# Second expert product by seven block products, with the weight sums made and stored during a plain first token block

## The diff under test

The tokens are now the outer loop: four blocks of 512 and one of 256, and each block goes through 16 stages (four for each expert, 256 hidden features each). So every block loads and splits all weights anew: `w1` on ScalarE and VectorE, `w2` likewise; GpSimd's split is gone. The gate now multiplies h rather than the result, so that all experts add up in the same PSUM banks.

In the second product a stage's h (tokens by hidden features) and its `w2` (hidden by output features) are cut into 2 by 2 blocks. Blocks after the first make seven products of sums of such blocks (`PRODUCTS`) in place of eight plain ones, with matmuls of 256 columns; VectorE makes the sums of h (`S1` to `S4`), and at the end of a block joins the seven results (`combine`). The sums of weights (`T1` to `T4`) are made once, in the first block, which does the plain product; they are split and stored to DRAM (`keep_sums`), and the later blocks load them from there. The first product has one PSUM bank where it had two.

The core of the diff:

```diff
-    UNIT = 384
-    UNITS = N // UNIT
-    TILES = UNIT // P
+    UNIT = 512
     KC = DM // P
-    RAW = 4
-    EARLY = 4
-    STEPS = E * UNITS
+    HD = DM // 2
+    STAGES_OF_EXPERT = STAGES // E
+    token_blocks = [(at, min(UNIT, N - at)) for at in range(0, N, UNIT)]
+    BLOCKS = len(token_blocks)
+    STEPS = BLOCKS * STAGES
...
+        A11, S3, A12, A22, S1, S2, S4, A21 = range(8)
+        B12, B11, B22, B21, T1, T2, T3, T4, ZERO = range(9)
+        BLOCKS_A = 7
+        sums_d = nc.dram_tensor("sums_d", (STAGES, P, 2, 4 * HD), F32, kind="Internal").ap()
...
-        UP_BANK = (4, 5)
-        FIRST_UP_BANK = 3
+        UP_BANK = 3
+        PRODUCTS = ((1, A11, B11), (2, A12, B21), (7, S3, T3), (4, A22, T4), (5, S1, T1), (6, S2, T2), (3, S4, B22))
+        FIRST_PART = 4
...
+            def load_w1(s):
+                wait(sp, up_done, 2 * (s - 1))
+                sp.dma_start(w1_raw[s % 2][:, :, :], w1[s % STAGES]).then_inc(w1_loaded[s % 2], 16)
+            def load_w2(s):
+                r = s % 2
+                wait(sp, product_done, products(s - 2) if s >= 2 else 0)
+                if s == 1:
+                    sp.wait_ge(x_done[LAST], PAIRS)
+                if plain(s - 2) and s >= 2:
+                    sp.wait_ge(sums_kept, 32 * (s - 1))
+                sp.dma_start(w2_raw[r][:, 0:4, :], w2[s % STAGES]).then_inc(w2_loaded[r], 16)
+                if not plain(s):
+                    sp.wait_ge(sums_kept, 32 * (s % STAGES + 1))
+                    for n, t in enumerate((w2_hi, w2_lo)):
+                        sp.dma_start(t[r][:, T1:T1 + 4, :].rearrange("p n d -> p (n d)").bitcast(F32),
+                                     sums_d[s % STAGES, :, n, :]).then_inc(sums_loaded[r], 16)
+            def keep_sums(s):
+                r = s % 2
+                sp.wait_ge(sums_ready, s + 1)
+                for n, t in enumerate((w2_hi, w2_lo)):
+                    sp.dma_start(sums_d[s, :, n, :],
+                                 t[r][:, T1:T1 + 4, :].rearrange("p n d -> p (n d)").bitcast(F32)).then_inc(sums_kept, 16)
...
+            for s in range(STEPS):
+                b, i = s // STAGES, s % STAGES
+                if s > 0:
+                    if s + 1 < STEPS:
+                        load_w1(s + 1)
+                    load_w2(s)
+                if plain(s):
+                    keep_sums(s)
+                if i == 2 and b + 1 < BLOCKS:
+                    load_gates(b + 1)
+                if i == 1 and b > 0:
+                    store_block(b - 1)
...
-                nc.gpsimd.tensor_scalar(w_hi[g][:, :, :], w_raw[:, g % RAW, :, :], 1.0, 1.0, ALU.mult,
-                                        ALU.mult).then_inc(w_hi_done, 1)
-                pool.wait_ge(w_hi_done, n + 1)
-                nc.gpsimd.tensor_tensor(w_lo[g][:, :, :], w_raw[:, g % RAW, :, :], w_hi[g][:, :, :].bitcast(F32),
-                                        ALU.subtract).then_inc(w_ready, 1)
+                nc.gpsimd.memset(w2_hi[r][:, ZERO, :].bitcast(F32), 0.0).then_inc(zeros_ready, 1)
...
+            def sums_hi_of(s):
+                r = s % 2
+                act.wait_ge(w2_summed, 4 * (s + 1))
+                nc.scalar.copy(w2_hi[r][:, T1:ZERO, :], w2_raw[r][:, T1:, :]).then_inc(sums_hi_done, 1)
...
+            w1_hi_of(1)
+            for s in range(STEPS):
+                b, begins = s // STAGES, s > 0 and s % STAGES == 0
+                h_hi_of(s, 0)
+                if s > 0 and s + 1 < STEPS:
+                    w1_hi_of(s + 1)
+                if begins and b > 1:
+                    keep_p1(b - 1)
+                w2_hi_of(s)
+                if plain(s):
+                    sums_hi_of(s)
+                h_hi_of(s, 1)
+                if not plain(s):
+                    h_hi_of(s, 2)
+                if begins and b == 1:
+                    for t in range(UNIT // P):
+                        plain_output(t)
...
+            def w2_sums(s):
+                raw = w2_raw[s % 2]
+                dve.wait_ge(w2_loaded[s % 2], 16 * (s // 2 + 1))
+                if s >= 2:
+                    dve.wait_ge(sums_kept, 32 * (s - 1))
+                nc.vector.tensor_tensor(raw[:, T1, :], raw[:, B12, :], raw[:, B11, :], ALU.subtract).then_inc(w2_summed, 1)
+                nc.vector.tensor_tensor(raw[:, T3, :], raw[:, B22, :], raw[:, B12, :], ALU.subtract).then_inc(w2_summed, 1)
+                dve.wait_ge(w2_summed, 4 * s + 1)
+                nc.vector.tensor_tensor(raw[:, T2, :], raw[:, B22, :], raw[:, T1, :], ALU.subtract).then_inc(w2_summed, 1)
+                dve.wait_ge(w2_summed, 4 * s + 3)
+                nc.vector.tensor_tensor(raw[:, T4, :], raw[:, T2, :], raw[:, B21, :], ALU.subtract).then_inc(w2_summed, 1)
+            def sums_lo_of(s):
+                r = s % 2
+                dve.wait_ge(sums_hi_done, s + 1)
+                nc.vector.tensor_tensor(w2_lo[r][:, T1:, :], w2_raw[r][:, T1:, :], w2_hi[r][:, T1:ZERO, :].bitcast(F32),
+                                        ALU.subtract).then_inc(sums_ready, 1)
...
+                dve.wait_ge(up_done, 2 * s + g + 1)
+                nc.vector.scalar_tensor_tensor(dst, banks[:, UP_BANK, 0:size].rearrange("p (n t) -> p n t", n=2), 0.0,
+                                               gate[b % 2][:, e, 0:size].rearrange("p (n t) -> p n t", n=2),
+                                               ALU.max, ALU.mult).then_inc(h_out, 1)
...
+                    nc.vector.tensor_tensor(a[S3], a[A11], a[A21], ALU.subtract).then_inc(h_summed, 1)
+                else:
+                    dve.wait_ge(h_out, 2 * s + 2)
+                    dve.wait_ge(h_summed, made + 1)
+                    nc.vector.tensor_tensor(a[S2], a[A22], a[S3], ALU.subtract).then_inc(h_summed, 1)
+                    nc.vector.tensor_tensor(a[S1], a[A21], a[A22], ALU.add).then_inc(h_summed, 1)
+                    dve.wait_ge(h_summed, made + 2)
+                    nc.vector.tensor_tensor(a[S4], a[A12], a[S2], ALU.subtract).then_inc(h_summed, 1)
...
+            w1_lo_of(1)
+            h_lo_of(0, 0)
+            w2_sums(0)
+            w2_lo_of(0)
+            for s in range(STEPS):
+                b, i = s // STAGES, s % STAGES
+                if plain(s):
+                    if s > 0:
+                        hidden(s, 0)
+                        h_lo_of(s, 0)
+                        w1_lo_of(s + 1)
+                        w2_sums(s)
+                    hidden(s, 1)
+                    if s > 0:
+                        w2_lo_of(s)
+                    h_lo_of(s, 1)
+                    sums_lo_of(s)
+                else:
+                    hidden(s, 0)
+                    h_sums(s, 0)
+                    if s + 1 < STEPS:
+                        w1_lo_of(s + 1)
+                    if i == 0 and b > 1:
+                        combine(b - 1, (0,))
...
                     else:
+                        w2_lo_of(s)
+                    hidden(s, 1)
+                    h_sums(s, 1)
+                    for part in range(3):
+                        h_lo_of(s, part)
+                    if i == 0 and b > 1:
+                        w2_lo_of(s)
+                        combine(b - 1, range(1, OUTS))
+            combine(BLOCKS - 1, range(OUTS))
...
+            def up(s, g):
+                if g == 0:
+                    pe.wait_ge(w1_ready, s + 1)
+                    if s % STAGES == 0:
+                        at, size = token_blocks[s // STAGES]
+                        pe.wait_ge(x_ready, PER_BATCH * ((at + size - 1) // S + 1))
+                wait(pe, h_out, 2 * s + g)
                 for c in range(KC):
-                    last = up_part(n % UNITS, g, c, UP_BANK[g % 2])
+                    last = up_part(s, g, c)
                 last.then_inc(up_done, 1)
-            def down(n, g):
-                pe.wait_ge(h_lo_ready, GROUPS * n + g + 1)
-                for t in range(TILES):
-                    if g == 0:
-                        wait(pe, tile_added, TILES * (n - 1) + t + 1)
-                    rows = slice(t * P, (t + 1) * P)
-                    for i, (a, b) in enumerate(((h_lo, w_hi), (h_hi, w_lo), (h_hi, w_hi))):
-                        last = nc.tensor.matmul(banks[:, t, :], a[g % 2][:, rows], b[g][:, 1, :],
-                                                start=g == 0 and i == 0, stop=g == GROUPS - 1 and i == 2)
-                    last.then_inc(down_done, 1)
...
+                for n, (p, a, w) in enumerate(PRODUCTS[first:end]):
+                    pe.wait_ge(h_ready, 3 * s - STAGES + (1 if a < A12 else 2 if a < S1 else 3))
+                    if i == 0 and b == 1:
+                        wait(pe, plain_out, PLAIN_BANK.index(P_BANK[p]) + 1 if P_BANK[p] in PLAIN_BANK else 0)
+                    elif i == 0:
+                        if p == 1:
+                            pe.wait_ge(p1_out, b - 1)
+                        else:
+                            pe.wait_ge(p_out, OUTS * (b - 2) + READ_BY[p])
```

(255 more changed lines are left out.)

171 lines of the change are left out of this document (105 added, 66 removed).

## The computation

```python
attn_out = softmax(masked(q @ k.T / sqrt(64))) @ v      # 4 x 8 x 576 x 64
x = attn_out.transpose(0, 2, 1, 3).reshape(2304, 512)
p = domain_probs / (domain_probs.sum(-1, keepdims=True) + 1e-09)
for e in range(4):                                       # w1[e]: 512 x 1024, w2[e]: 1024 x 512
    h = np.maximum(x @ w1[e], 0.0)
    out += p[:, e:e + 1] * (h @ w2[e])
```

## Where the time went without the edit

| quantity | value |
|---|---|
| median of 3 runs | 1034.43 us (1033.4 to 1034.48) |
| profiled execution: time / span | 1033.05 us / 1031.3 us |
| TensorE busy (matmuls) | 1000.4 us, 97% |
| VectorE busy | 331.5 us, 32% |
| ScalarE busy | 272.7 us, 26% |
| GpSimd busy | 269.9 us, 26% |
| bytes moved by DMA | 37.62 MB, 36 GB/s over the span |
| granted TensorE clock | 1.00 of full speed |

### Its profile

One profiled execution on the slowest core, in us unless ns is written; L12 is line 12 of the kernel. 1 busy time (PEld: TensorE's weight loads), 2 busy tenths in 40 slices (PEclk: granted clock), 3 DMA queues, 4 the chain that ended last, 5 costly groups with the idle time before them and its releaser, 6 DMA issues.

```text
span 1031.3 us, 13778 instructions
## 1 busy us (share of the span) xinstructions
PE 1000.4 (97%) x5580; PEld 891.4 (86%) x5580; DVE 331.5 (32%) x629; ACT 272.7 (26%) x723; POOL 269.9 (26%) x261
## 2 busy tenths in 40 slices
PE   7999999979999999999999999999999999999998
PEld 6777777779999999999999999999999999999997
DVE  6788877761222112221222122221222122212221
ACT  6888888841111111111111111111111111111110
POOL 6677777766000004600000064000000820000000
PEclk9999999999999999999999999999999999999999
DMA  3222222413000001300000022000000200000000
GB/s 100 76 75 74 76 75 75 129 62 106 1 1 1 1 1 55 109 1 1 1 1 1 1 82 83 1 1 1 1 1 1 82 1 31 31 1 31 31 31 31
DMA packets 30846, 37.62 MB, mean 36 GB/s; under 512 B 22208, under 2 KB 22208, under 8 KB 30784
## 3 DMA queue, kind: packets, MB, share of 16 engines
q1 hardware_dynamic: 30784, 36.74, 11.6%
HBM read 32.02 MB, written 4.72 MB: 36 GB/s over the span
## 4 chain that ended last, share of the span: by engine, by line
PE 89%; ACT 6%; DVE 3%; issue 1%; POOL 1%; POOLq 0%; DVEq 0%
PE banks L651 39%; PE banks L732 39%; PE banks L612 3%; PE banks L633 3%; ACT probs L362 2%; PE banks L593 2%; ACT pT_hi L368 2%; PE banks L595 1%; DVE neg_max L448 1%; ACT x_moved L374 1%; DVE pT_lo L462 1%; PE banks L645 1%; DVE x_sum L472 1%; PE banks L667 1%; POOL w_lo L326 0%
## 5 line engine op out<-in xcount | busy, mean ns | idle before, releaser
L732 PE MATMUL banks<-w_hi,h 128*128 128x512 f32 x1152 | 389.7, 392 | 0.0
L487 DVE SCALAR_TENSOR_TENSOR h<-banks,h 128x384 fp32r<-128x384 f32 x192 | 107.1, 558 | 644.3 <-ACT h L386 644.2
L386 ACT ACTIVATE h<-banks 128x384 fp32r<-128x384 f32 x192 | 94.5, 492 | 706.0 <-PE banks L651 706.0
L651 PE MATMUL banks<-x_lo,w_hi 128*128 128x384 f32 x768 | 259.0, 337 | 3.7 <-POOL w_lo L326 2.9
L651 PE MATMUL banks<-x_hi,w_hi 128*128 128x384 f32 x768 | 259.1, 337 | 0.0
L651 PE MATMUL banks<-x_hi,w_lo 128*128 128x384 f32 x768 | 258.0, 336 | 0.0
L732 PEld LDWEIGHTS banks<-w_hi,h 128*128 128x128 f32 x1152 | 216.2, 188 | 40.3
L732 PE MATMUL banks<-w_lo,h 128*128 128x512 f32 x576 | 227.5, 395 | 0.0
L323 POOL TENSOR_SCALAR w_hi<-w_raw 128x1024 fp32r<-128x1024 f32 x32 | 33.6, 1050 | 499.7 <-PE banks L732 499.7
L651 PEld LDWEIGHTS banks<-x_lo,w_hi 128*128 128x128 f32 x768 | 144.3, 188 | 12.7 <-POOL w_lo L326 3.3
L651 PEld LDWEIGHTS banks<-x_hi,w_lo 128*128 128x128 f32 x768 | 144.2, 188 | 8.3
(11 more groups left out here) (61 smaller groups left out, 629.8 us busy)
## 6 DMA issues: line engine op xcount, KB each, us to landing
w_raw<-w SPq DMA_DIRECT2D x32, 512.0 KB, 3.4
qk_raw<-qk SPq DMA_DIRECT2D x15, 608.0 KB, 4.7
v_raw<-v SPq DMA_DIRECT2D x32, 160.0 KB, 2.7
out<-total SPq DMA_DIRECT2D x18, 256.0 KB, 2.1
qk_raw<-qk SPq DMA_DIRECT2D x1, 320.0 KB, 2.8
qk_raw<-qk SPq DMA_DIRECT2D x1, 288.0 KB, 3.4
gate_raw<-gates SPq DMA_DIRECT2D x1, 36.0 KB, 2.6
```

The lines of the kernel that those rows point to most:

```text
L386: nc.scalar.activation(h_hi[g % 2], banks[:, bank, 0:UNIT], ACT.Relu).then_inc(h_hi_ready, 1)
L487: nc.vector.scalar_tensor_tensor(h_lo[g % 2], banks[:, bank, 0:UNIT], 0.0, h_hi[g % 2].bitcast(F32), ALU.max, ALU.subtract).then_inc(h_lo_ ...
L651: last = nc.tensor.matmul(banks[:, bank, 0:UNIT], a[g][:, 0, c * P:(c + 1) * P], b[:, at:at + UNIT], start=c == 0 and i == 0, stop=c == KC ...
L732: last = nc.tensor.matmul(banks[:, t, :], a[g % 2][:, rows], b[g][:, 1, :], start=g == 0 and i == 0, stop=g == GROUPS - 1 and i == 2)
```

## A guess before measuring

TensorE was taken to bound the expert part, with its saving given back where it now waits: 1034 - 35 + 38 + 22 + 12 = 1071 us, taken as 1065 us, range 1030 to 1090 with 8 in 10; slower 0.72.

## On the chip

Run time went up by 6.4%.

The changed kernel takes 1099.51 us (median of 4 runs, 1096.02 to 1103.04) against 1033.91 us before: a ratio of 1.0636, 95% interval 1.0597 to 1.0674. It is slower, by more than the range of the prediction allowed.

A forecast was written before the change was run, and what follows sets the result against it.

The forecast's parts named there:

- the plain first block 38 us: Plain block: store, loads and splits close a loop of 13.7 us against 11.1 us of TensorE; sixteen stages lose about 38 us.
- the last block 22: 256-token block: 5.25 us of TensorE a stage, against a 6.4 us VectorE/ScalarE chain and 6.8 us of loads; about 22 us lost.
- attention 2: Gates and the first split, put on busy engines, cost 2 us.
- 6 us were taken off: Whole kernel: the sum gave 1071 us, but transfers may overlap better than that, so 1065 us was taken.
- TensorE's work falls by 35 us: Expert part: old `down` 400 us, new 89 plus 275 plus 2 us, `up` stays at 400; about 35 us less on TensorE.
- The start costs 3 us and block changes 7: Expert part: one `up` bank and VectorE's splits ahead cost 3 us at its start; `combine` delays `hidden` at three block changes, 7 us.
- The strongest case for a faster kernel: If queue and transfers run ahead, only block changes and start cost: about 1011 us; chance of faster 0.23.

## Review

### Why the prediction was right in direction and too low in size

The prediction was slower, 1065 us (1030 to 1090); it came to 1099.5 us. Its mechanism for the largest loss was right; three terms of its sum were too small (the plain first block 38 us against 48.9, the last block 22 against 27.9, attention 2 against 9.2), and 6 us were taken off without a ground. The main cause is the plain first block: each stage's loads of weights stood in one queue behind the store of the stage before, that store waited for VectorE's last operation, and the splits waited for the loads. This loop took about 13.7 us where TensorE needs 10.9. With the store issued one stage later and nothing else changed, the kernel fell from 1099.5 to 1050.6 us. The second cause is the last block of 256 tokens, which loads and splits a full set of weights for half the matmuls: without that (and with the store and the first gates moved) the kernel, which then works in its last block with the weights of the block before, takes 1017.7 us, 16.2 under the 1033.9 of the kernel before.

Point by point:

- *TensorE's work falls by 35 us.* Right. By the lengths of pieces in the traces (of the runs in which TensorE had no gap), `up` went from 192 x 2.10 = 403 us to about 64 x 5.47 + 16 x 2.88 = 396, and `down` from 192 x 2.08 = 399 us to 16 x 5.44 + 48 x 5.02 + 16 x 2.52 = 368: about 38 us. The gain is smaller than one eighth of `down` because matmuls of 256 columns cost 0.1196 us, more than half of the 0.2267 us of 512.
- *The plain block's loop takes 13.7 us a stage.* Right in mechanism and size: the twelve stages in 164.45 us are 13.7 us each. The term for the block, 38 us, is the one that was furthest off: 48.9 us measured. (Its own 2.6 us a stage would make 41.6 in sixteen.) One stage has the gates' broadcasts in the queue as well and takes 20.15 us, 6.4 more than the others, which the sum left out; and TensorE alone needs 10.88 us a stage, not 11.1, which adds about 3 us to the loss.
- *Transfers may overlap better than the sum says, so 1065 in place of 1071.* Wrong. No row supported that step; the plain block's stages took the 13.7 us that the sum had.
- *The last block loses 22 us, its chain on VectorE and ScalarE taking 6.4 us a stage.* Too small, and right in mechanism only in part. The chain of splits takes 6.6 us a stage, as measured with the sums' loads left out (1090.2 us). But the stages take 7.05 us, because a loop that the forecast did not have mostly closes later: `w2` has two buffers, so its load is issued when the stage two before has been used, lands 5.6 to 6.7 us later, and is then split ahead of `hidden`; 13.8 to 14.9 us for two stages. Without loads and splits of weights the kernel was 27.9 us faster. The forecast's 22 us lies between its two limits, the chain (16 x 1.15 = 18 us) and the transfers (16 x 1.55 = 25 us).
- *Gates and the first split cost attention 2 us.* The term furthest off in proportion: 9.2 us. The last of the sixteen operations of VectorE that each follow a head pair came at 214.13 us before and at 223.36 after. Three things add up: the gate arithmetic on VectorE held up the maxima of a head pair and TensorE with them for 3.2 us, the gates' broadcasts held up the loads of q and k (17.5 us for a pair that otherwise takes 13.1; moved, the kernel was 5.0 us faster, with overlapping intervals), and the pair beside the split of `w1` takes 1.5 us more than others. Only the broadcasts were moved in a run; the other two are read from the trace (lines below).
- *The start costs 3 us and block changes 7.* Right: the first wait for `hidden` is 6.0 us where the start before had one of 2.9, and each of the two changes between full blocks takes 2.8 us more than ordinary stages; in the change to the last block TensorE waits 2.5 us.

The lines of the attention term, from the timelines; the first is of the kernel before, the others of the changed one, where TensorE waits 3.24 us behind the gate arithmetic:

```profile
214.13 0.16 DVE L453 TENSOR_SCALAR sum_eps<-prob_sum 128x10 f32<-128x10 f32 x1
...
28.45 0.63 PE L914 MATMUL banks<-ident,probs 128*128 128x128 f32 x4 [3.24 <-DVE pT_lo L640]
...
223.36 0.16 DVE L631 TENSOR_SCALAR sum_eps<-prob_sum 128x10 f32<-128x10 f32 x1
```

With these sizes the sum is 1033.9 - 38 + 48.9 + 27.9 + 9.2 + 3 + 8 = 1093 us. Of the 6 to 7 us still missing, 2 are the end of the kernel (5.3 us behind the last matmul, 3.3 before); the rest was not traced.

The granted clock fell in the plain block as well, to 0.94 of full speed. By the chain of waits that costs nothing there: TensorE does not stand in the loop, and the slower matmuls fill time in which it would have waited. With the store moved the clock is 1.00 and the stage is 10.88 us without further help.

The strongest case for a faster kernel, 1011 us if queues and transfers ran ahead, was within reach of TensorE: with the store and the first gates moved and the last block's loads and splits left out, the kernel takes 1017.7 us. That a complete kernel gets there is not shown; with the store and the gates moved and nothing left out it took 1045.6 us.

### What to carry to other kernels

Follow a queue's order across stages: a store that waits for a stage's last result, put ahead of the next stage's loads, turns two buffers into one and makes a loop that none of the busy shares shows. A saving in matmuls has to be weighed against the work of each weight set, which does not shrink with the block of tokens: the remainder block pays in full. And once a loop is found, look for the one behind it before pricing its removal (a stage of 6.6 us fell to 6.3, not to 5.4).

### What the runs showed of the hardware

A matmul of 256 columns is 0.1196 us (24 in 2.87 us) and one of 512 columns 0.2267 us (12 in 2.72 us), both at full clock; two points make it about 12.5 ns a matmul beside 0.418 ns a column. The Trainium skill, "TensorE: Matmul & The Clock Gate", in the section "Wait — 56ns, not 53.3ns?", gives N / 2.4 GHz plus about 2.5 ns at full clock, by which an estimate is 109 and 216 ns; these float32 matmuls take more, and the measurement decides.

After a wait of 2.46 us in the plain block, TensorE's first matmuls of 512 columns still started 0.23 to 0.36 us apart; then, from 269.0 to 272.5 us of the span, the granted clock was 0.52, which is the level of 1.2 GHz, and they started 0.43 us apart in place of 0.23.

Small operations of VectorE can take as long as GpSimd's beside them. The first sum of gates, 18 elements wide, took 1.53 us and ended within 0.05 us of a GpSimd subtraction that ran beside it. Of four products of the same size a little later, the first took 0.48 us and again ended within 0.05 us of a GpSimd subtraction; the fastest took 0.16 us. The Trainium skill, "SBUF — State Buffer", in the section "SBUF: two separate sides", says of the port pair that the two engines share that a VectorE operation with two inputs in SBUF and a GpSimd operation that reads SBUF exclude each other: whichever starts first has the pair for its whole length, and the other blocks. The trace agrees with 1.53 us, though no run here took GpSimd's operation away.

A load lands later behind what the queue issued ahead of it: q and k landed 7.5 us after issue behind the gates' broadcasts, against a median of 4.9. The Trainium skill, "DMA: Bandwidth & Descriptors", in the section "Queues, rings and completion order", says that descriptors on one DMA engine are consumed in ring order. The trace agrees with 7.5 us, though loads that merely share the DMA engines would be late as well.
